# All eight heads of a batch at once in an attention woven into a mixture-of-experts kernel

### What does this kernel compute?

```python
# x: 8 batches, 8 heads, 512 tokens, 64; state: 8, 8, 32 states, 64
scores = scale * x @ state^T                  # softmax over the 32 states of a head
xread  = softmax(scores) @ state              # 512 rows a batch
scores2 = scale * state @ x^T                 # softmax over the 512 tokens
sread  = softmax(scores2) @ x                 # 32 rows a batch
x = concat([xread, sread], axis=2)            # -> 4608 rows of 512 (heads side by side)
x = relu(x @ w_in) ** 2 @ w_out               # 512 -> 2048 -> 512
# then: cosine logits against 8 embeddings, each row goes to its best expert:
# out = gate * (relu(x @ w1[e]) @ w2[e])      # 512 -> 1024 -> 512
```

### What does the change do?

Two units of four heads become one pass over eight heads, with even heads (u = 0) and odd heads (u = 1) kept apart. States are no longer spread into a block-diagonal tile with a mask; one transpose turns all of them. The scores are eight products of 64 rows by 32 columns of the array, and the read of the states for the tokens is eight products of 32 by 64. The scores are turned for the softmax over states, and turned back, by 32x32 transposes on VectorE, where TensorE had transposed them. The softmax over tokens is no longer scaled before it is used: the result of the read is. State reads go to their place in DRAM (`parked`) and come back once, to be turned on TensorE before the ninth block. The read for the tokens now ends in banks 0, 1, 6 and 7, and comes once, ahead of the last `outer` of a block. Ahead of the first block there is one lane.

```diff
-FIRST_ORDER = (0, 8, 1, 2, 3, 9, 10, 4, 11, 12, 7, 16, 17, 15, 18, 19)
-WARM_AFTER = {8: 5, 2: 2, 4: 1, 12: 14, 7: 2, 15: 2}
+STEPS = Steps(0, 1, 2, 3, 4, 4, 5, 5, 6, 6, 7, 8, 9)
+FIRST_STEPS = Steps(4, 6, 7, 8, 9, 9, 10, 10, 11, 11, 12, 13, 14)
+T_BANK = (0, 1, 6, 7)
+WARM_FIRST, WARM_STATES, WARM_TOKENS, WARM_SCORE = 5, 12, 2, 60
-LOGITS_AT = [2, 2, 3, 2, 1, 3, 3, 2, 2, 2, 3, 2, 1, 3, 1, 0]
+LOGITS_AT = [2, 2, 2, 1, 2, 2, 2, 2, 2, 2, 3, 3, 3, 4, 0, 0]
...
 # TensorE: job(a, k) is gone, in its place
+            def turn_states(a):
...
+                nc.tensor.transpose(PS[:, 6, 0:P], s_cur[:, :, :].rearrange("p u d -> p (u d)"), ident[:, :]
+                                    ).then_inc(st_mm, 1)
+            def score(a):
...
+                for c in range(CD):
+                    for u in range(2):
+                        last = nc.tensor.matmul(PS[c * NS:(c + 1) * NS, JOB + u, :],
+                                                s_t[u * D:(u + 1) * D, c * NS:(c + 1) * NS],
+                                                x_head[u * D:(u + 1) * D, c, :], start=True, stop=True)
+                last.then_inc(score_mm, 1)
+            def read_states(a):
...
+                for u in range(2):
+                    for t in range(TT):
+                        for c in range(CD):
+                            h = 2 * c + u
+                            last = nc.tensor.matmul(PS[c * NS:(c + 1) * NS, JOB, u * D:(u + 1) * D],
+                                                    score_of(u)[:, t * P + c * NS:t * P + (c + 1) * NS],
+                                                    x_tok[:, t, h * D:(h + 1) * D], start=(t == 0), stop=(t == TT - 1))
+                last.then_inc(read_mm, 1)
+            def read_tokens(a):
+                pe.wait_ge(a_ready, a * 2 + 2)
+                if not is_first(a):
+                    pe.wait_ge(read_scaled, a * 2 + 2)
+                    pe.wait_ge(relu_done, a * CF1)
+                mark(a)
+                for u in range(2):
+                    for c in range(CD):
+                        last = nc.tensor.matmul(PS[u * D:(u + 1) * D, T_BANK[c], :], s_cur[c * NS:(c + 1) * NS, u, :],
+                                                wide[c * NS:(c + 1) * NS, u, :], start=True, stop=True)
+                last.then_inc(t_mm, 1)
+            def turn_rest():
+                pe.wait_ge(ld_rest, 16 * 2 * UH)
...
+                for c in range(CD):
+                    for t in range(2):
+                        last = nc.tensor.transpose(PS[:, T_BANK[c], t * P:(t + 1) * P], x_tok[:, t, c * P:(c + 1) * P],
+                                                   ident[:, :])
...
                 for f in range(CF1):
                     hidden(b, f, n)
-                    for of, k in woven(b, a, f):
-                        job(of, k)
+                    beside(b, a, f)
                     if f >= 1:
                         outer(b, f - 1, tiles)
                 if a is not None:
-                    for k in JOBS_LAST:
-                        job(a, k)
+                    read_tokens(a)
+                elif n == S:
+                    turn_rest()
                 outer(b, CF1 - 1, tiles)
 # ScalarE
+            def t_hi(a, n):
+                act.wait_ge(t_mm, a + 1)
+                for c in range(CD):
+                    nc.scalar.activation(xt_hi[:, c, 0:n], PS[:, T_BANK[c], 0:n], ACT.Copy).then_inc(xhi_done, 1)
 # VectorE
+            def turn(a, u):
+                seq = Chain(dve, tok_seq[u], a * TOK_SEQ)
+                dve.wait_ge(score_copied, a * 2 + u + 1)
+                seq.link(nc.vector.transpose(attn_of(u), score_of(u)))
+            def back(a, u):
...
+                nc.vector.transpose(wide[:, u, :], attn_of(u)).then_inc(a_ready, 1)
+            def read_scale(a, u):
+                dve.wait_ge(read_mm, a + 1)
...
+                nc.vector.tensor_scalar(parked[:, u, :], PS[:, JOB, u * D:(u + 1) * D], inv2[:, u:u + 1], None, ALU.mult
+                                        ).then_inc(read_scaled, 1)
```

More of the change, by code:

```diff
@@ L38 @@
 W1_QUARTERS, W2_QUARTERS = (0, 1), (2, 3)
[L40 to L43, removed]
-FIRST_ORDER = (0, 8, 1, 2, 3, 9, 10, 4, 11, 12, 7, 16, 17, 15, 18, 19)
-FIRST_LINES = ([(0, k) for k in (0, 1, 2, 3, 4, 7, 16, 17)] + sum(FIRST_AT, []) + [(1, k) for k in JOBS_LAST],
-               [(0, k) for k in (8, 9, 10, 11, 12, 15, 18, 19)])
-WARM_FIRST = 5
-WARM_AFTER = {8: 5, 2: 2, 4: 1, 12: 14, 7: 2, 15: 2}
+Steps = namedtuple("Steps", "states xa xb score exp_tokens turn shift a2 exp_states read normal0 normal1 back")
+STEPS = Steps(0, 1, 2, 3, 4, 4, 5, 5, 6, 6, 7, 8, 9)
+FIRST_STEPS = Steps(4, 6, 7, 8, 9, 9, 10, 10, 11, 11, 12, 13, 14)
+LATE_A2, LATE_READ = 2, 3
+X_BANK = (7, 6, 7, 6)
+X_FIRST_BANK = (2, 3, 4, 5)
+T_BANK = (0, 1, 6, 7)
+WARM_FIRST, WARM_STATES, WARM_TOKENS, WARM_SCORE = 5, 12, 2, 60
 AHEAD = 2
-EMB_AT = {f: (2 * (f - 8), 2 * (f - 8) + 1) for f in range(8, 12)} | {13: (NE + 4,)}
+EMB_AT = {6: (0, 1), 7: (2, 3), 8: (4,), 9: (5,), 10: (6,), 11: (7,), 12: (8, 9, 10), 13: (11, 12), 14: (13, 14, 15),
+          15: (16, 17)}
 GAHEAD = 4
-LOGITS_AT = [2, 2, 3, 2, 1, 3, 3, 2, 2, 2, 3, 2, 1, 3, 1, 0]
+LOGITS_AT = [2, 2, 2, 1, 2, 2, 2, 2, 2, 2, 3, 3, 3, 4, 0, 0]
 SELB = 9
-UNIT_SEQ = 7
+TOK_SEQ, ST_SEQ = 6, 3
 LOGIT_BLK = TT * NE + 11 + TT
@@ L155, in bass_attention_two_moe @@
         relu_t, g_full = relu_g[:, 0, :], relu_g[:, 1, :]
[L156 to L160, removed]
+        x_tok = sb("x_tok", [P, TT, H * D])
+        x_head = sb("x_head", [P, CD, S])
         y_t = x_head
[L162 to L166, removed]
+        wide = sb("wide", [P, 2, S])
+        s_in = sb("s_in", [P, 2, D])
+        s_cur = sb("s_cur", [P, 2, D])
+        s_t = sb("s_t", [P, P])
+        parked = sb("parked", [P, 2, D])
         junk = sb("junk", [P, DM], BF16)
         emb = sb("emb", [P, NE, DM])
-        mx = sb("mx", [P, TT * UH])
-        sm = sb("sm", [P, TT * UH])
-        mx2 = sb("mx2", [P, 1])
+        mx = sb("mx", [P, 2, S // NS])
+        sm = sb("sm", [P, 2, S // NS])
+        mx2 = sb("mx2", [P, 2])
+        nb2 = sb("nb2", [P, 2])
+        sum2 = sb("sum2", [P, 2])
+        inv2 = sb("inv2", [P, 2])
         junk_1 = sb("junk_1", [P, 1])
-        nb2 = sb("nb2", [P, 1])
-        sm2 = sb("sm2", [P, 3])
-        attn1 = x_head1[:, 0, :].rearrange("p (t q) -> p t q", t=TT)
         stage = y_sb[:, :, :].rearrange("p t d -> p (t d)")
@@ L199, in bass_attention_two_moe @@
         ones = sb("ones", [P, P])
+        upper = sb("upper", [P, P])
+        iota_b = sb("iota_b", [P, P])
         rb = sb("rb", [P, NT * NE])
@@ L277, in bass_attention_two_moe @@
         x_v = x.rearrange("b h (t p) d -> b p t h d", p=P)
-        s_v = state.rearrange("b h n d -> b (h n) d")
+        s_v = state.rearrange("b (c u) n d -> b c n u d", u=2)
         win_v = w_in.rearrange("(c p) f -> p c f", p=P)
@@ L297, in lane @@
[L297 to L327, removed]
+        def steps(a):
+            return FIRST_STEPS if isinstance(a, int) and a == 1 else STEPS
+        def e2_of(a, u):
+            return x_head[:, 2 + u, :] if is_first(a) else wide[:, u, :]
@@ L329, in yb, with score_of, attn_of, load_state @@
+        def score_of(u):
+            return x_head[:, u, :]
+        def attn_of(u):
+            return x_head[:, 2 + u, :]
         def yb(b, f, t, tiles=TT):
             return b * (CF1 * TT) + f * tiles + t + 1
[L332 to L340, removed]
+        def load_state(eng, a, quarters):
+            for c in quarters:
+                eng.dma_start(s_in[c * NS:(c + 1) * NS, :, :],
+                              s_v[bass.ds(a, 1), c, :, :, :].rearrange("a n u d -> n u (a d)")).then_inc(ld_s, 16)
@@ L346, in _, with next_state, next_tokens, park @@
         def _(sp):
[L347 to L357, removed]
-                for t in range(TT):
-                    sp.dma_start(x_tok[:, t, :].rearrange("p (h d) -> p h d", h=UH), tokens_of(a, g, t)
-                                 ).then_inc(ld_x, 16)
-            load_state(0, 0)
+            def next_state(a):
+                sp.wait_ge(st_ready, a)
+                load_state(sp, a, range(UH))
+            def next_tokens(a):
+                sp.wait_ge(read_mm, a)
+                for t in range(TT):
+                    load_tokens(sp, a, t, ld_x)
+            def park(a):
+                sp.wait_ge(read_scaled, a * 2 + 2)
+                for c in range(UH):
+                    sp.dma_start(moe_rows[bass.ds(a * ROWS + S, NS), c * P:(c + 1) * P],
+                                 parked[c * NS:(c + 1) * NS, :, :].rearrange("n u d -> n (u d)")).then_inc(parked_out, 16)
+            load_state(sp, 0, range(2))
             for t in range(2):
-                first_x(sp, 0, t)
-            for t in range(2):
-                first_x(sp, 1, t)
+                load_tokens(sp, 0, t, ld_first[t])
             sp.dma_start(tau_t[:, :], tau.partition_broadcast(P)).then_inc(ld_c, 16)
```

(325 more changed lines are left out.)

295 lines of the change are left out of this document (39 added, 256 removed).

### What did one profiled run look like?

One profiled execution on the slowest core, in us unless ns is written; L12 is line 12 of the kernel. 1 busy time (PEld: TensorE's weight loads), 2 busy tenths in 40 slices (PEclk: granted clock), 3 DMA queues, 4 the chain that ended last, 5 costly groups with the idle time before them and its releaser, 6 DMA issues.

```text
span 1386.5 us, 23692 instructions
## 1 busy us (share of the span) xinstructions
PE 1354.7 (98%) x6887; PEld 1105.1 (80%) x6888; DVE 620.0 (45%) x1311; ACT 541.8 (39%) x861; POOL 214.5 (15%) x324
## 2 busy tenths in 40 slices
PE   8999999999999999999999999699999999999997
PEld 6887787787887887877878888678888888888886
DVE  5445444544544453554453446853222173223521
ACT  4554435444444335345344354143222263223521
POOL 3110000000000000000000000444322254322532
PEclk9999999999999999999999999799999999999999
DMA  4431001001001000000000000543111164312310
GB/s 124 150 97 48 16 2 47 15 1 46 16 0 46 16 15 31 16 15 31 15 0 31 1 31 3 207 165 107 42 42 38 45 234 139 106 38 101 102 44 32
DMA packets 67267, 78.11 MB, mean 56 GB/s; under 512 B 44672, under 2 KB 44704, under 8 KB 67232
## 3 DMA queue, kind: packets, MB, share of 16 engines
q1 hardware_dynamic: 49920, 39.84, 9.3%
q0 software_dynamic: 9984, 28.34, 6.2%
q10 hardware_dynamic: 7328, 9.49, 2.0%
HBM read 59.81 MB, written 18.89 MB: 57 GB/s over the span
## 4 chain that ended last, share of the span: by engine, by line
PE 92%; DVE 3%; ACT 1%; issue 1%; DMA 1%; ACTq 0%; DVEq 0%; POOL 0%; POOLq 0%
PE PS L649 27%; PE PS L633 26%; PE PS L742 15%; PE PS L768 14%; PE PS L753 2%; PE PS L570 1%; PE PS L611 1%; PE PS L724 1%; PE PS L594 1%; PE PS L588 1%; DVE sel_b L1358 1%; PE PS L618 1%; DMA x_tok<-in_x_dram 1%; PE PS L603 1%; PE PS L599 0%
## 5 line engine op out<-in xcount | busy, mean ns | idle before, releaser
L1158 DVE TENSOR_TENSOR g_lo<-relu_g,g_hi 128x512 fp32r<-128x512 f32 (+1 forms) x144 | 95.5, 663 | 391.4 <-ACT g_hi L896 391.3
L883 ACT ACTIVATE relu_g<-PS 128x512 f32<-128x512 f32 (+1 forms) x144 | 82.6, 574 | 408.2 <-PE PS L633 394.7
L649 PE MATMUL PS<-wout_hi,g_hi 128*128 128x512 f32 x544 | 224.5, 413 | 3.0 <-DVE g_lo L1158 2.8
L633 PE MATMUL PS<-xt_hi,win_hi 128*128 128x512 f32 (+1 forms) x576 | 218.4, 379 | 0.0
L633 PE MATMUL PS<-xt_hi,win_lo 128*128 128x512 f32 (+1 forms) x576 | 217.9, 378 | 0.0
L633 PE MATMUL PS<-xt_lo,win_hi 128*128 128x512 f32 (+1 forms) x576 | 217.7, 378 | 0.0
L649 PE MATMUL PS<-wout_hi,g_lo 128*128 128x512 f32 x544 | 213.3, 392 | 0.0
L649 PE MATMUL PS<-wout_lo,g_hi 128*128 128x512 f32 x544 | 212.4, 390 | 0.0
L1166 DVE CUSTOM_DVE_ANT_0 junk<-y_sb,emb 128x512 bf16<-128x512 f32 x256 | 176.2, 688 | 6.3 <-DVE logit_blk L1166 2.0
L649 PEld LDWEIGHTS PS<-wout_hi,g_hi 128*128 128x128 f32 x544 | 102.4, 188 | 43.7 <-issue 23.2
L742 PE MATMUL PS<-we_hi,xg_hi 128*128 (+1 forms) x312 | 125.7, 403 | 0.4 <-DVE xg_lo L1407 0.4
(11 more groups left out here) (222 smaller groups left out, 1802.8 us busy)
## 6 DMA issues: line engine op xcount, KB each, us to landing
we_raw<-in_moe_w_dram SPq DMA_DIRECT2D x28, 1024.0 KB, 5.3
moe_rows<-y_sb ACTq DMA_DIRECT2D x32, 256.0 KB, 2.2
x_tok<-in_x_dram SPq DMA_DIRECT2D x60, 128.0 KB, 2.6
y_sb<-in_moe_w_in_dram POOLq DMA_DIRECT2D x8, 512.0 KB, 3.9
y_sb<-in_moe_w_out_dram POOLq DMA_DIRECT2D x8, 512.0 KB, 3.9
emb<-in_moe_expert_emb_dram SPq DMA_DIRECT2D x4, 512.0 KB, 4.3
x_g<-moe_rows,gather_idx POOLq DMA_INDIRECT x42, 3.5
gate_g<-gates,gather_idx POOLq DMA_INDIRECT x40, 2.3
```

The lines of the kernel that those rows point to most:

```text
L633: last = nc.tensor.matmul(PS[:, f % 2, 0:n], w[:, c, f * P:(f + 1) * P], v[:, c, 0:n], start=(m == 0), stop=(m == 3 * CD - 1))
L649: last = nc.tensor.matmul(PS[:, YB + t, :], v[:, f % 2, t * P:(t + 1) * P], w[:, f, :], start=(f == 0 and m == 0), stop=(f == CF1 - 1 and ...
L883: nc.scalar.activation(relu_t[:, 0:n], PS[:, f % 2, 0:n], ACT.Relu).then_inc(relu_done, 1)
L1158: nc.vector.tensor_tensor(g_lo[:, f % 2, 0:n], g_full[:, 0:n], g_hi[:, f % 2, 0:n].bitcast(F32), ALU.subtract).then_inc(glo_done, 1)
```

### How long did it take before?

| what | before |
|---|---|
| time, median of 3 | 1388.6 us (1388.34 to 1388.62) |
| the profiled execution, its own time | 1388.31 us |
| its span in the profile | 1386.5 us |
| TensorE busy | 1354.7 us, 98% |
| VectorE busy | 620.0 us, 45% |
| ScalarE busy | 541.8 us, 39% |
| share of the chain of waits on TensorE | 92% |
| one steady block, from one first hidden product to the next | 99.5 us |

### What was predicted before the run?

It took TensorE time of attention to bound the blocks: 4.7 us saved a batch, 33 us over seven, less about 1 us of start and 0.9 us of parked transposes, net 31, giving 1358 us, range 1348 to 1373.

### What happened to the run time?

The kernel now needs 2.9% less time.

The changed kernel takes 1348.66 us (1348.04 to 1349.55), 39.8 us less than the 1388.48 us of the kernel before over its four executions; the ratio to the kernel before is 0.9711, 95% interval 0.9699 to 0.9722. The forecast was 1358, range 1348 to 1373.

A forecast was written before the change was run, and what follows sets the result against it.

The forecast's parts named there:

- TensorE never rests in the blocks, so each microsecond taken off it counts: In the blocks, TensorE time of attention is what counts: 11.3 us a batch before, 4.7 us less after.
- Eight products overlap as two did, so one burst of about 1.1 us replaces two: Score and token read in attention: if eight products overlap, one burst each replaces two, saving 1.0 us each a batch.
- the strongest way to a slower kernel: Attention bursts: products overlap only two at a time, 16 instructions take 4.0 us, not 1.0; about 1404 us; slower 0.09.
- The state read keeps its 64 instructions, about 2.1 us: State read in each batch's attention: instruction count unchanged, so about 2.1 us and no saving.
- forecast net of 31: Whole kernel: 33 us saved in seven batches, less about 1 us of later start and 0.9 us of parked-read transposes.
- 19 transposes of 36 go, and VectorE's idle time hides the turns: Attention of a batch: TensorE drops 2.1 us of transposes; VectorE hides four turns of about 0.7 us each.
- The forecast had 4.7: TensorE us saved a batch: transposes 2.1, score and token read 1.0 each, three switches instead of six 0.6.
- The start comes about 1 us later: Ahead of the first block: eight heads' softmax passes serially through VectorE, delaying the first hidden product, at 24.5 us, about 1.
- The parked reads add eight transposes, 0.9 us: Parked state reads, turned on TensorE: eight added transposes cost 0.9 us, counted against the gain.
- the forecast had 33: The seven batches inside blocks: 4.7 us saved in each, 33 us together.

### Why was the prediction right, and where its terms were off?

The main cause of the 39.8 us is TensorE time that left the eight-head attention of each block: a looped block went from 99.93 to 93.67 us, 6.27 less, with TensorE never idle there in either kernel. Six of them give 37.6 us, the first block 7.9, and a later start takes 5.9 back.

- "TensorE never rests in the blocks, so each microsecond taken off it counts": right. With 16 transposes a block put back on TensorE, and VectorE copying where it had turned, the kernel took 1359.65 us, 1.8 us more for each of the six blocks that had them, against 1.74 us of transposes in the chain.
- "Eight products overlap as two did, so one burst of about 1.1 us replaces two": right. Score and token read take 1.02 and 1.04 us for all eight heads. Extra score products took 1.02 us on eight parts of the array, 1.87 on four and 3.55 on two, so with only two side by side the two bursts would have cost about 5 us more a batch (an estimate from 2 x (3.55 - 1.02); the token read was not spread over fewer parts in any run). This was the strongest way to a slower kernel, and it did not happen.
- "The state read keeps its 64 instructions, about 2.1 us": this term was mis-sized. It takes 1.03 us, because four parts share it instead of two; in the old form, 64 stationary columns on two parts, extra bursts put into the changed kernel's blocks took 1.99. The sum priced an instruction at 33 ns by the row of before, where that was the pace of a part (62 ns) shared by two. That is 1.1 us a batch, about 7.5 us in seven, where the whole gain came out 8.8 us above the forecast net of 31.
- "19 transposes of 36 go, and VectorE's idle time hides the turns": the difference is right, the count was 44 and is 25. VectorE's turns are hidden: a turn lasts 708 ns, near a copy's 684, and TensorE does not idle in the looped blocks.
- By the rows of the two chains the 6.27 us of a batch are: transposes 2.1, score 1.0, state read 1.1, token read 1.1, three switches (the 0.2 us by which wide products are longer behind a packed burst) 0.6, and about 0.3 in wide products behind transposes, which take 2.74 to 2.77 us where others take 2.72 and of which there are fewer now. The forecast had 4.7.
- "The start comes about 1 us later": mis-sized, it came 5.9 us later, at 30.37 instead of 24.47. All eight heads' softmax is one chain on VectorE of 12 us, and two of its operations waited for GpSimd's weight split: 1.40 and 2.32 us, 0.69 and 0.18 once GpSimd was made to wait. Such waits cost 2.85 us here and 1.5 in the kernel before, so they are 1.4 of the 5.9; tokens that landed 0.5 us later and 0.7 us of keep-warm products behind VectorE are also in it, and the remaining 3.3 us (an estimate by difference) are left to the one serial chain. With GpSimd made to wait, and 44 instead of 60 keep-warm products (products between the score and the token read whose results nobody uses), the start came at 26.31, 4.1 us earlier (0.7 of it from tokens that landed earlier), and the time fell to 1344.94 us. With fewer keep-warm products alone the time was 1350.8 us: the 13.6 us that the chain of waits puts on them is not theirs to give, since VectorE's chain, which the token read also waits for, ends only 0.7 us before them.
- "The parked reads add eight transposes, 0.9 us": the transposes took 0.87 us, and the two last blocks grew by 0.34.
- The first block gained 1.7 us more than a looped one, which the forecast did not have. From the first hidden to the first `outer` product it went from 7.49 to 5.91 us. In the chain of the kernel before (first two rows) ScalarE makes the exponentials of batch 0 for 1.60 us before it turns to the first hidden slice; in the changed kernel (last two rows) it starts on that slice as soon as the products end. No run moved this work alone.

```profile
27.61 1.60 ACT wide L865 x4
29.21 0.49 ACT relu_g L883
...
30.37 3.02 PE PS L619 x12
33.41 0.61 ACT relu_g L867
```

That the time lies inside the range, 0.7 us above its lower end, is partly luck. The seven blocks with attention gained 45.5 us where the forecast had 33, and the start cost 4.9 us more than forecast; these two errors partly cancelled. With the start of the forecast the time would have been near 1344 us (an estimate: 1348.7 - 4.9), below the range.

### What carries over to other kernels?

Price a burst of small products by how many fall on one part of the array, and by their stationary and moving columns together, not by the number of instructions alone: a price per instruction that was read with two parts in use is half of a part's pace. Where one engine fills a loop, each operation that another engine can do in its idle time shortens the loop by its full length. A stretch ahead of the loop is another matter: there the longest chain counts, and an engine that was busy beside it, even with work of its own, can lengthen it.

### What did the hardware show that was not expected?

- 64 instructions (32 products of 32 stationary and 32 moving columns) over four parts of the array took 0.69 us, 11 ns from one to the next. The Trainium skill, "TensorE: Matmul & The Clock Gate", section "Wait — 56ns, not 53.3ns?", states a floor of about 25 ns from start to start however small the product; over four parts this case is below it, and the measurement decides. On each part they are 43 ns apart, above that floor.
- A VectorE addition of 128x16 took 2.32 us beside a GpSimd subtraction of 2.36 us, and 0.18 without it. In the kernel before the same addition took 1.64 us in the same situation, so part of this was there already.
- TensorE, 2.75 us idle between keep-warm products and token read, had a granted clock of 0.59 and then 0.56 (near the level of 1.2 GHz) in the next two stretches of 4 us, and the first twelve hidden products there took 5.41 us instead of 3.02. That was the kernel with 44 keep-warm products instead of 60; with GpSimd's split later as well there was no such gap, and they took 3.02.
